# Halved key loads, a new load order and moved low parts in a fused attention and two-layer kernel

### What is the reference?

```python
def _attn_ref(q, k, v, tau):            # q, k, v: (4, 8, 576, 64)
    scores = scale * np.matmul(q, k.transpose(0, 1, 3, 2))
    thresh = np.max(scores, axis=-1, keepdims=True) - tau
    scores = np.where(scores >= thresh, scores, -1000000000.0)
    scores = scores - np.max(scores, axis=-1, keepdims=True)
    attn = np.exp(scores)
    attn = attn / (np.sum(attn, axis=-1, keepdims=True) + 1e-09)
    return np.matmul(attn, v)
...
x = attn_out.transpose(0, 2, 1, 3).reshape(2304, 512)
h = x @ w_in                            # layer 1, w_in (512, 2048)
x = (h * np.clip(h + 3.0, 0.0, 6.0) / 6.0) @ w_out
h = x @ w2_in                           # layer 2
out = (h - np.tanh(h)) @ w2_out
```

### Which lines change?

- A row half of the array gets only its own 288 of the 576 keys, so that each key transfer has half the bytes; the q transfers are as before.
- On ScalarE's queue tau is loaded ahead of q and k instead of behind those of the first head. On SyncE's queue the first v (and with it the first block of w_in and the first block of w_out) waits until q and k of both heads have landed.
- In the last pair the half of W is formed, high and low, in the places of `x_ops` that the first chunk doesn't use, and is stored from there instead of from slot 2; slot 2 is then loaded ahead of that store. The second chunk's first two operands wait for that store.
- In the last pair ScalarE rounds the second x operand one round earlier, ahead of the last unit's exponential, and GpSimd forms both low parts in a row, where VectorE formed the second.

```diff
--- before.py
+++ after.py
@@ -12,10 +12,10 @@
 HI_ROUNDS, OUT_HI_ROUND = (1, 2), 3
-LAST_HI_ROUNDS, X_HI_ROUNDS, LAST_OUT_HI_ROUND = (1, 1), (2, 4), 4
+LAST_HI_ROUNDS, X_HI_ROUNDS, LAST_OUT_HI_ROUND = (1, 1), (2, 3), 4
 SUM_ROUND, INVERT_ROUND, NORM_ROUND, LAST_NORM_ROUND = 0, 2, 2, 3
 LO_ROUNDS, OUT_LO_ROUND = (1, 3), 4
-LAST_LO_ROUNDS, X_LO_ROUND, X_LO_DVE_ROUND = (1, 2), 3, 4
+LAST_LO_ROUNDS, X_LO_ROUND = (1, 2), 3
 PEELED = 4
@@ -256,6 +256,8 @@
                 eng.wait_ge(h_ready, H_BASE[GROUPS])
+            elif chunk == 1 and n < 2:
+                eng.wait_ge(a_stored, 16 * HALVES)

@@ -345,6 +347,12 @@

+        def half_ops(last, par, part):
+
+            if last:
+                return x_ops[:, part].rearrange("p a t -> p (a t)").rearrange("p (k c) -> p k c", k=4)
+            return slot[:, 1 + par, part, 0:4, :]
+
         def within(par, w):
@@ -364,11 +372,12 @@
                 for head in range(2):
-                    for half in halves:
-                        for to, dram in ((q_raw, qT), (k_raw, kT)):
+                    for half, keys in zip(halves, (slice(0, HALF), slice(HALF, SEQ))):
+                        for to, dram, columns in ((q_raw, qT, slice(0, SEQ)), (k_raw, kT, keys)):
                             of_pair = dram.rearrange("(i h) d s -> h i d s", h=2)[head]
-                            src = of_pair[j] if isinstance(j, int) else                                 of_pair[bass.ds(j, 1)].rearrange("o d s -> (o d) s")
-                            sp.dma_start(to[par][head][half], src).then_inc(qk_loaded[par][head], 16)
+                            src = of_pair[j][:, columns] if isinstance(j, int) else \
+                                of_pair[bass.ds(j, 1), :, columns].rearrange("o d s -> (o d) s")
+                            sp.dma_start(to[par][head][half, columns], src).then_inc(qk_loaded[par][head], 16)

@@ -429,7 +438,7 @@
                 if q < 3:
-                    sp.wait_ge(a_stored, 16 * (2 if q == 0 else HALVES + q - 2))
+                    sp.wait_ge(a_stored, 16 * (2 if q == 0 else HALVES - 1))
                 else:
@@ -459,8 +468,9 @@
             for head in range(2):
-                for to, dram in ((q_raw, qT), (k_raw, kT)):
-                    sp.dma_start(to[0][head][0:HD], dram[head]).then_inc(qk_loaded[0][head], 16)
+                for to, dram, columns in ((q_raw, qT, slice(0, SEQ)), (k_raw, kT, slice(0, HALF))):
+                    sp.dma_start(to[0][head][0:HD, columns], dram[head][:, columns]).then_inc(qk_loaded[0][head], 16)
+            sp.wait_ge(qk_loaded[0][1], 64)
             load_v(0, 0)
@@ -474,6 +484,7 @@
                     load_slot(1)
+                    load_slot(2)
                 if not last:
@@ -483,8 +494,8 @@
                 if last:
-                    store_half(0, PAIRS - 1, slot[:, 2, :, 0:4, :])
-                    load_slot(2)
+                    store_half(0, PAIRS - 1, x_ops[:, 0:2].rearrange("p e a t -> p e (a t)").rearrange(
+                        "p e (k c) -> p e k c", k=4))
                 if not (isinstance(i, int) and i < 2):
@@ -568,7 +579,7 @@
                 raw = par == 0
-                hi, lo = slot[:, 1 + par, 0, 0:4, :], slot[:, 1 + par, 1, 0:4, :]
+                hi, lo = half_ops(last, par, 0), half_ops(last, par, 1)

@@ -581,7 +592,8 @@
                     if last and r == X_LO_ROUND:
-                        split_x(0)
+                        for n in range(2):
+                            split_x(n)
                     if r == (LAST_NORM_ROUND if last else NORM_ROUND) and not first:
@@ -865,12 +877,10 @@

+            act.dma_start(tau_col, tau.partition_broadcast(P).rearrange("p a b -> p (a b)")).then_inc(tau_loaded, 16)
             for head in range(2):
-                for to, dram in ((q_raw, qT), (k_raw, kT)):
-                    act.dma_start(to[0][head][HD:P], dram[head]).then_inc(qk_loaded[0][head], 16)
-                if head == 0:
-                    act.dma_start(tau_col, tau.partition_broadcast(P).rearrange("p a b -> p (a b)")
-                                  ).then_inc(tau_loaded, 16)
+                for to, dram, columns in ((q_raw, qT, slice(0, SEQ)), (k_raw, kT, slice(HALF, SEQ))):
+                    act.dma_start(to[0][head][HD:P, columns], dram[head][:, columns]).then_inc(qk_loaded[0][head], 16)
             act.wait_ge(zeroed, 1)
@@ -886,14 +896,16 @@
                         take_x(i - 2, par)
+                    if last and r == X_HI_ROUNDS[1]:
+                        round_x(0, 1)
                     for u in scored_in(r, last):
...
                         if r == hi_rounds[n]:
-                            round_half(i, par == 0, slot[:, 1 + par, 0, 0:4, :], n, 2)
-                    if last and r in X_HI_ROUNDS:
-                        round_x(0, X_HI_ROUNDS.index(r))
+                            round_half(i, par == 0, half_ops(last, par, 0), n, 2)
+                    if last and r == X_HI_ROUNDS[0]:
+                        round_x(0, 0)
                     if r == (LAST_OUT_HI_ROUND if last else OUT_HI_ROUND):
@@ -1066,11 +1078,6 @@
                         take_scores(UNITS * i + u, *within(par, u), first and u < 4)
-                    if last and r == X_LO_DVE_ROUND:
-                        dve.wait_ge(x_hi_done, 2)
-                        dve.tensor_tensor(folded(x_ops[:, x_at(0) + 1, 1, :]), x_source(0, 1),
-                                          folded(x_ops[:, x_at(0) + 1, 0, :]).bitcast(F32), ALU.subtract
-                                          ).then_inc(x_lo_done, 1)
                     finish(i, par, r, first)
```

### What does the profiler show before the change?

How to read it: one execution, slowest core, us unless ns; L and a number is a source line. 1 busy time by engine, 2 the same in 40 slices (tenths; PEclk the granted TensorE clock), 3 DMA queues, 4 the chain that set the end, 5 groups by cost and what they waited for, 6 DMA issues and landing times.

```text
span 1068.9 us, 23724 instructions
## 1 busy us (share of the span) xinstructions
PE 1053.7 (99%) x8896; PEld 907.6 (85%) x8896; DVE 572.5 (54%) x1236; ACT 518.1 (48%) x961; POOL 382.2 (36%) x471
## 2 busy tenths in 40 slices
PE   6999999999999999999999999999999999999998
PEld 4777777777799888888888888898988888888887
DVE  6888888889734335335435455634533533533311
ACT  5788887878744334424333444532422423332322
POOL 2444444444532543533443444221212122222222
PEclk9999999999999999999999999999999999999999
DMA  6767685758586965866767787864565373565361
GB/s 168 212 194 208 187 232 180 216 184 239 202 291 251 344 243 214 313 241 244 290 236 260 268 326 258 293 224 160 196 228 207 140 283 143 203 208 196 99 216 61
DMA packets 82022, 236.72 MB, mean 221 GB/s; under 512 B 7440, under 2 KB 11536, under 8 KB 79888
## 3 DMA queue, kind: packets, MB, share of 16 engines
q1 hardware_dynamic: 81472, 234.97, 64.2%
q10 hardware_dynamic: 464, 0.59, 0.2%
HBM read 187.83 MB, written 47.71 MB: 220 GB/s over the span
## 4 chain that ended last, share of the span: by engine, by line
PE 95%; issue 1%; DVE 1%; ACT 1%; DMA 1%; ACTq 0%; POOL 0%; POOLq 0%; DVEq 0%
PE h_ps L699 30%; PE y_ps L749 19%; PE y_ps L753 19%; PE turned L667 8%; PE scores L648 6%; PE turned L628 6%; PE h_ps L726 4%; PE scores L642 1%; DVE probs L1024 1%; PE turned L621 1%; PE turned L632 1%; DMA x_raw<-kT_dram 1%; DVE probs L1033 0%; ACT probsT L866 0%; ACT expo L849 0%
## 5 line engine op out<-in xcount | busy, mean ns | idle before, releaser
L597 POOL TENSOR_TENSOR g_lo<-g,g_hi 128x512 fp32r<-128x512 f32 (+1 forms) x160 | 187.0, 1191 | 509.8 <-ACT g_hi L953 509.8
L699 PEld LDWEIGHTS h_ps<-x_ops,slot 128*128 128x128 f32 x2688 | 339.0, 191 | 11.5
L699 PE MATMUL h_ps<-x_ops,slot 128*128 128x256 f32 x2688 | 342.0, 282 | 0.0
L849 ACT ACTIVATE expo<-probs,neg_max 128x576 f32<-128x576 f32 x144 | 109.3, 776 | 40.6 <-DVE probs L1024 39.3
L1024 DVE TENSOR_SCALAR_CACHE_REDUCE probs<-scores,consts 128x576 f32<-128x576 f32 x144 | 112.4, 814 | 16.1 <-PE scores L648 14.5
L749 PE MATMUL y_ps<-g_hi,wout_hi 128*128 128x512 f32 (+1 forms) x320 | 119.4, 373 | 0.8 <-POOL g_lo L597 0.8
L749 PE MATMUL y_ps<-g_hi,wout_lo 128*128 128x512 f32 (+1 forms) x320 | 119.2, 373 | 0.0
L749 PE MATMUL y_ps<-g_lo,wout_hi 128*128 128x512 f32 (+1 forms) x320 | 118.9, 372 | 0.0
L667 PEld LDWEIGHTS turned<-v_nat,probsT 128*64 128x64 f32 x2624 | 85.0, 137 | 34.5 <-issue 22.0
L753 PE MATMUL y_ps<-wout_hi,g_hi 128*128 128x512 f32 x288 | 114.2, 397 | 0.0
L1033 DVE SCALAR_TENSOR_TENSOR probs<-probs,thresh,expo 128x576 f32<-128x576 f32 x144 | 112.5, 817 | 3.1 <-ACT expo L849 1.3
(11 more groups left out here) (90 smaller groups left out, 1389.8 us busy)
## 6 DMA issues: line engine op xcount, KB each, us to landing
slot<-ws SPq DMA_DIRECT2D x80, 1024.0 KB, 5.3
slot<-ws SPq DMA_DIRECT2D x64, 768.0 KB, 7.0
ws<-slot SPq DMA_DIRECT2D x16, 1024.0 KB, 5.2
ws<-prep SPq DMA_DIRECT2D x16, 1024.0 KB, 9.2
v_nat<-v_dram SPq DMA_DIRECT2D x16, 520.0 KB, 5.3
w_block<-w_in_dram SPq DMA_DIRECT2D x32, 256.0 KB, 5.5
wout_raw<-w_out_dram SPq DMA_DIRECT2D x32, 256.0 KB, 4.9
t_sum<-kT_dram SPq DMA_DIRECT2D x32, 144.0 KB, 4.4
```

The source lines that it names most:

```text
L597: pool.tensor_tensor(g_lo[:, q % 2, fi, 0:width], g[:, fi, 0:width], g_hi[:, q % 2, fi, 0:width].bitcast(F32), ALU.subtract).then_inc(g_lo ...
L699: last = pe.matmul(h_ps[:, bank, 0:HALF_T], slot[:, q % 3, wp, a, kb * P:(kb + 1) * P], x_ops[:, b, xp, kb * HALF_T:(kb + 1) * HALF_T], st ...
L849: act.activation(expo[:, side], probs_at(w, 0, SEQ), ACT.Exp, bias=neg_max[:, side:side + 1], scale=-1.0).then_inc(exp_done, 1)
```

### How fast was the old version?

| | |
|---|---|
| median of 3 runs | 1071.37 us |
| the profiled execution's own time | 1070.78 us |
| its span | 1068.9 us |
| TensorE matmul busy | 1053.7 us (99%) |
| TensorE weight loads (overlapped) | 907.6 us (85%) |
| VectorE, ScalarE, GpSimd busy | 572.5, 518.1, 382.2 us |
| granted TensorE clock | full speed in every slice |
| DMA | 236.72 MB, mean 221 GB/s |

### What was expected?

TensorE was taken to bound the kernel, busy 1053.7 us in a span of 1068.9. The sum was written as 1071.4 - 1.3 (start) - 0.7 (end of attention) = 1069.3 us, range 1067.8 to 1071.2.

### What happened to the run time?

Change in run time: -0.3%.

The changed kernel takes 1067.96 us (median of 8 runs, 1067.79 to 1068.18); the kernel before, beside it, 1071.22 us (8 runs, 1070.75 to 1071.58). The ratio is 0.997, 95% interval 0.9959 to 0.9981: 3.26 us or 0.3% faster, inside the range that was given, and 1.3 us faster than forecast. The profiled execution took 1068.06 us with a span of 1066.3 us. That of before took 1070.78 us, close to the lowest of its times, so the two executions that the traces show differ by 2.72 us (2.6 us of span) and not by 3.26.

A forecast was written before the change was run, and what follows sets the result against it.

The forecast's parts named there:

- The term of the end: End of attention: the first hidden product's 0.98 us wait shrinks as GpSimd forms the second low part; 0.7 us gain.
- that of the start: Start of the kernel: the odd head's keys land earlier and its unit is scored sooner; 1.3 us gain, bounded by 1.77.
- Where the time could come from: TensorE idles noticeably only at the two places changed; a gain there passes almost whole to the end, none elsewhere.
- the halved key loads inside the loop: Attention loop: halving these key loads frees no critical wait; no gain counted.
- The bound: Start: at most 1.77 us to gain before unit 1's score, as TensorE is free at 7.33 us, not 9.10.
- The odd head: Start: with half the key bytes and no v beside them, its loads were estimated at 7.2 to 7.8 us.
- The forecast's worry that tau first delays the even head: Start: tau ahead of ScalarE's loads may delay the even head by up to 0.4 us.
- the normalization: End of attention: it moves back by 1.3 us or more, just inside the first hidden product's 1.67 us.
- the third slot: End of attention: forming the last half of W elsewhere only lets this slot load early; nothing waited for it.
- The feared losses: Held-back v and W block land late, GpSimd's sums delay thresholds, late normalization stalls TensorE: about 1073.8 us; slower had 0.07.

### Why was the prediction right, and which term was too small?

**The cause.** The kernel became 3.26 us faster (1071.22 to 1067.96 us) mainly because the keys of the odd head, the second unit that TensorE scores, land 2 us earlier, now that v and the weights wait behind them and each key transfer has half the bytes: their last transfer took 4.0 us instead of 5.9, and from 6 to 8 us the DMA engines were 4% busy instead of 95%. This start was worth 2.58 us with the end of attention left as it was. The remaining 0.69 us come at the end of attention, where TensorE waits 0.45 us instead of 0.98 for the operands of x. No amount of TensorE's work changed: it is busy for 1053.6 us against 1053.7.

**How the number came out.** The forecast was 1069.3 us, with a range from 1067.8 to 1071.2. The measured time lies 0.16 us inside the lower end. The forecast's terms, 1071.4 - 1.3 - 0.7, add up to 1069.4 and not 1069.3. The term of the end was met (0.7 for 0.69 us), that of the start was half of what was measured (1.3 for 2.58 us). So the place of the gain was foreseen, and that the time still fell inside the range is in part luck.

**Where the time could come from: right.** It was argued that TensorE idles only at the start and between attention and the first layer, and that a gain there reaches the end whole. In the traces the score of the odd head's first unit moved from 9.10 to 7.08 us, and the first product with v from 15.86 to 13.83; the rest of attention took 273.06 us in both. So the halved key loads inside the loop brought nothing that shows there, as forecast, though they move 4.7 MB less. They weren't changed by themselves.

**The start: right mechanism, size too small.** The forecast took 1.3 us and called 1.77 us, the idle time in front of the odd head's score, the most. The traces show 2.03, the medians 2.58. Four things were missed:

- The load that mattered was another. The forecast read SyncE's loads, which took at most 4.9 us. The keys that TensorE waited for came by ScalarE's queue: issued at 3.14 us, they took 5.9 us. After the change they were issued at 3.05 us and took 4.0 us.
- The bound was wrong. It took TensorE as free at the end of the first unit's record (6.00 + 1.33 = 7.33). In the changed kernel the second unit starts 1.17 us after the first, over the tail of its record of 1.33 us, and the first started 0.09 us earlier: 9.10 - 7.08 = 2.02.
- The odd head was put at 7.2 to 7.8 us. SyncE, which waits for both heads before it issues v, issued it at 7.05, so both had landed by then.
- The size was read from one profiled execution. The kernel before took 1070.78 us in it and 1071.22 in the median; the changed kernel took 1068.06 in its profiled execution and 1067.96 in the median. So 0.54 us of the measured gain isn't in the pair of traces. Without the hold of v four of ten runs of the changed kernel took at least 0.89 us more than the other six, and with it all eight lie within 0.4. That this uneven part is the odd head's arrival wasn't shown: none of the four was profiled.

**Which part of the start did it: no single one.** Each row is one kernel: the longest time to landing of ScalarE's loads of q and k, the start of the odd head's first score and of the first product with v in its profiled execution, and the median and mean of its times, all in us. In every row the odd head's score starts with the landing of ScalarE's last keys, issued at 3.04 to 3.14 us.

| kernel | longest landing | odd head scored | first product with v | median | mean |
|---|---|---|---|---|---|
| before | 5.9 | 9.10 | 15.86 | 1071.22 | 1071.22 |
| before, with only the hold of v added | 5.3 | 8.48 | 15.24 | 1069.82 | 1069.88 |
| changed, v not held and first keys full | 5.3 | 8.43 | 15.19 | 1070.01 | 1070.04 |
| changed, v not held | 4.8 | 7.89 | 14.65 | 1068.83 | 1069.26 |
| changed, first keys full | 4.4 | 7.44 | 14.20 | 1068.76 | 1068.75 |
| changed, end of attention as before | 4.0 | 7.05 | 14.03 | 1068.65 | 1068.76 |
| changed, tau third | 3.8 | 6.95 | 13.70 | 1068.06 | 1068.03 |
| changed | 4.0 | 7.08 | 13.83 | 1067.96 | 1067.98 |

Holding v and halving the first keys each bring the landing and the time down, and together more than either. Tau first goes with an earlier odd head beside full keys (9.10 to 8.43 with v not held, 8.48 to 7.44 with v held, one trace each), and putting it back cost nothing once v was held and the keys were halved. The forecast's worry that tau first delays the even head can't be read from the traces: the even head began at 5.91 with it and at 5.69 without, but with it and the end of attention as before at 5.34. The hold keeps back v and also the blocks of weights and the next pair's q and k behind it; which of them slowed the keys wasn't tested.

The Trainium skill, DMA: Bandwidth & Descriptors, section "Anatomy of one DMA — SWDGE (gpsimd) path", gives a fixed cost of about 2.0 us for a transfer on another path (issued from GpSimd) and a term that grows with the bytes. The rows here agree that most of an undisturbed transfer's time doesn't come from its bytes: at the head of the queues the load of tau, 0.5 KB, landed 2.9 us after the start of its issue and that of q, 144 KB, 3.1 us after. What the change took away came on top of that.

**The end: right.** The forecast let GpSimd's second low part end at 290.4 to 290.9 us in the time of the trace before, and took 0.7 us of gain. It ended at 288.80, which is 290.83 with the start's shift of 2.03 added; the wait fell by 0.53 us, from 0.98 to 0.45. The second low part took 1.80 us and not 1.28. The forecast also had the normalization, moved behind that low part, end just inside the first hidden product; it ended at 288.76 + 1.26 = 290.02, ahead of that product's end at 290.57.

**One term was put at nothing that can count.** The forecast said that nothing waited for the third slot, so that loading it ahead of the last store was worth nothing. With only the start changed, TensorE waited 0.40 us for that slot in the profiled execution, and the stretch from the first hidden product to the output's first took 12.88 us instead of 12.39. This isn't because the start is earlier: the load and its use moved together, by 2.17 and 2.18 us. The load took 7.7 us to land, against 6.5 in the kernel before and 6.2 in the one with only the hold added, where nobody waited. How often it is late isn't known. The runs of that kernel have six values from 1068.42 to 1068.73 and three from 1069.03 to 1069.29, the profiled one among the three, so the median gain of 0.69 us at the end needn't contain this wait.

**The feared losses didn't come.** V, issued at 7.05 us, was waited for by nobody at 13.83 us. GpSimd's first sums of W began after 1.54 us of idle time, released by VectorE's mask and not by W's transfer, as in the kernel before.

### What carries over to other kernels?

Read the first microseconds as a queue of transfers: what the first products need goes alone, and what is used 7 us later waits for its landing. One line of hold was worth 1.4 us here; halved bytes brought 0.8 to 1.2 us. Look at every queue that brings a part of the operand, as the last part to land sets the start. An idle entry in front of a matmul group isn't the most that can be won there, as back-to-back groups overlap in the records; take the start-to-start distance of neighbours instead. Compare two traces of the same instructions before a few tenths of a us are put down to an edit. A slot that "nothing waits for" in one trace may land only just in time: compare its landing with its use before its early load is called worthless.

### What did the runs show of the hardware?

- Two elementwise operations on VectorE and GpSimd went slower side by side: VectorE's mask took 1.39 us instead of 0.81, and GpSimd's second low part, begun beside it, 1.80 us instead of 1.28; the first low part, begun ahead of the mask, kept its 1.28. GpSimd's low part of w_out took 1.73 us in the kernel before, begun beside VectorE's low part, and 1.28 in the changed kernel with VectorE idle (the kernel before, then the changed one):

```profile
290.78 1.73 POOL L537 TENSOR_TENSOR wout_lo<-wout_raw,wout_hi 128x512 fp32r<-128x512 f32 x1
...
289.98 1.28 POOL L548 TENSOR_TENSOR wout_lo<-wout_raw,wout_hi 128x512 fp32r<-128x512 f32 x1
```

  The Trainium skill, GPSIMD Engine Reference, section "Specifications", says that GpSimd's SBUF interfaces are shared with VectorE and that there is contention with VectorE's instructions that have two SBUF inputs; the trace agrees, both VectorE operations read two tensors.
- The same group of four score matmuls took 1.33 us near 6 us and 0.76 from 12 us on, while the granted clock reads 1.00, the level of 2.4 GHz, in every stretch from the span's start:

```profile
12.16 0.76 PE L660 MATMUL scores<-x_raw,q_even 64*128 64x288 f32 x4
...
0.00:6.00 6.00, 0.09 (x2) 0.12 (x2) 0.68 (x6) 1.49 (x2) 0.70 (x6) 1.00 0.50 144
6.00:10.00 4.00, 4.00 (x16) 1.92 (x16) 2.37 (x5) 1.46 (x2) 0.83 (x2) 1.00 0.44 135
10.00:12.00 2.00, 2.00 (x13) 1.40 (x9) 1.82 (x5) 0.31 (x2) 0.23 (x2) 1.00 0.96 353
12.00:20.00 8.00, 7.57 (x109) 5.73 (x106) 7.64 (x17) 7.27 (x12) 3.54 (x9) 1.00 0.93 224
```

  (Stretch of the changed kernel, its length, busy time of TensorE, weight loads, VectorE, ScalarE and GpSimd, then granted clock, DMA share and GB/s.) The clock column doesn't explain the slow start; its cause wasn't tested. It lasted longer in some executions: the eight transposes behind the first scores took 1.52 us from 10.60 in the changed kernel and 1.97 us from 10.57 in the same start with the end of attention as before. Whether that adds to the spread of the times is open.
- The halved transfers have as many packets of half the size (under 2 KB: 15632 for 11536), and no cost of that showed in attention, which took 273.06 us from the first product with v to the last in both traces.
